# Moving the stores of kept weights from SyncE's DMA queue to ScalarE's in a fused attention and mixture kernel

**Profiler page.** How to read it: one execution, slowest core, us unless ns; L and a number is a source line. 1 busy time by engine, 2 the same in 40 slices (tenths; PEclk the granted TensorE clock), 3 DMA queues, 4 the chain that set the end, 5 groups by cost and what they waited for, 6 DMA issues and landing times.

```text
span 1324.4 us, 22631 instructions
## 1 busy us (share of the span) xinstructions
PE 1306.8 (99%) x8119; PEld 1240.9 (94%) x8119; DVE 878.8 (66%) x1510; ACT 581.0 (44%) x1161; POOL 489.6 (37%) x498
## 2 busy tenths in 40 slices
PE   8999999999999999999999999989999999999998
PEld 7899999999889898989898988989999999999998
DVE  8877587577687666767675757564655656574666
ACT  7875354354535453626263535232332424232242
POOL 6653021404353536363635432322241514224150
PEclk9999999999999999999999999999999999999999
DMA  9723122215486979696969685898686777868735
GB/s 329 243 89 106 47 72 58 95 49 198 165 320 257 353 267 359 228 362 224 387 229 369 249 321 223 290 357 290 226 293 201 276 266 248 285 233 281 237 146 176
DMA packets 134832, 311.31 MB, mean 235 GB/s; under 512 B 8032, under 2 KB 84160, under 8 KB 126528
## 3 DMA queue, kind: packets, MB, share of 16 engines
q1 hardware_dynamic: 134720, 309.82, 65.2%
HBM read 189.16 MB, written 120.64 MB: 234 GB/s over the span
## 4 chain that ended last, share of the span: by engine, by line
PE 79%; DMA 9%; DVE 6%; POOL 3%; issue 1%; ACT 1%; SPq 1%; ACTq 0%; POOLq 0%; DVEq 0%
PE bank L898 38%; PE bank L1007 17%; PE bank L967 11%; PE bank L964 8%; DMA down_raw<-w_down 4%; DMA down_kept<-dsum_hl 2%; DVE up_hl L1716 2%; PE bank L814 2%; PE bank L797 2%; PE bank L781 1%; DMA up_hl<-up_kept 1%; DVE dsum_hl L1745 1%; DMA fast_w<-down_kept 1%; DVE down_hl L1721 1%; POOL dsum L724 1%
## 5 line engine op out<-in xcount | busy, mean ns | idle before, releaser
L898 PE MATMUL bank<-xc_h,up_hl 128*128 128x384 f32 x2240 | 587.9, 336 | 5.7 <-DMA up_hl<-up_kept 2.7
L898 PEld LDWEIGHTS bank<-xc_h,up_hl 128*128 128x128 f32 x2240 | 406.3, 188 | 12.9 <-issue 3.0
L898 PE MATMUL bank<-xc_l,up_hl 128*128 128x384 f32 x1120 | 374.7, 335 | 0.0
L967 PE MATMUL bank<-down_hl,hid_h 128*128 128x512 f32 x768 | 238.0, 391 | 1.7 <-DVE down_hl L1721 1.7
L1007 PE MATMUL bank<-fast_h,fast_w 128*128 128x384 f32 x896 | 234.8, 337 | 0.7 <-DMA fast_w<-down_kept 0.7
L898 PEld LDWEIGHTS bank<-xc_l,up_hl 128*128 128x128 f32 x1120 | 210.3, 188 | 1.4
L967 PEld LDWEIGHTS bank<-down_hl,hid_h 128*128 128x128 f32 x768 | 143.1, 188 | 31.0 <-DVE down_hl L1721 3.6
L1007 PEld LDWEIGHTS bank<-fast_h,fast_w 128*128 128x128 f32 x896 | 163.1, 187 | 1.0 <-DMA fast_w<-down_kept 1.0
L662 POOL TENSOR_TENSOR up_raw<-up_raw 128x256 f32<-128x256 f32 x48 | 45.9, 956 | 293.6 <-DMA up_raw<-w_up 158.9
L1007 PE MATMUL bank<-fast_l,fast_w 128*128 128x384 f32 x448 | 150.9, 337 | 0.0
L967 PE MATMUL bank<-down_hl,hid_l 128*128 128x512 f32 x384 | 149.9, 390 | 0.0
(11 more groups left out here) (160 smaller groups left out, 1773.4 us busy)
## 6 DMA issues: line engine op xcount, KB each, us to landing
up_kept<-up_hl SPq DMA_DIRECT2D x32, 1792.0 KB, 10.1
up_hl<-up_kept SPq DMA_DIRECT2D x32, 1792.0 KB, 9.0
fast_w<-down_kept SPq DMA_DIRECT2D x56, 1024.0 KB, 5.6
down_kept<-dsum_hl SPq DMA_DIRECT2D x32, 1024.0 KB, 5.2
up_raw<-w_up SPq DMA_DIRECT2D x48, 512.0 KB, 5.0
down_raw<-w_down SPq DMA_DIRECT2D x96, 256.0 KB, 3.3
down_kept<-down_hl SPq DMA_DIRECT2D x32, 512.0 KB, 5.2
v_sb<-vw SPq DMA_DIRECT2D x44, 256.0 KB, 4.4
```

Of the source, the lines that this page charges most:

```text
L898: mm = nc.tensor.matmul(ps[:, 0:HALF], a[quad % UP_BUFS][:, w, k, :], b[x][:, k, :], start=(n == 0 and not add), stop=(n == 5), skip_group ...
L967: mm = nc.tensor.matmul(ps[:], x[a][:, t // 3, t % 3 * P:t % 3 * P + P], w[b], start=start, stop=stop)
```

**Timings so far.**

| | before |
|---|---|
| median of 3 runs | 1324.85 us |
| profiled execution: its own time / its span | 1326.15 / 1324.4 us |
| PE busy | 1306.8 us (99%) |
| DVE / ACT / POOL busy | 878.8 / 581.0 / 489.6 us |
| DMA: moved, mean rate | 311.31 MB, 235 GB/s |
| chain of waits | PE 79%, DMA 9%, DVE 6%, POOL 3% |

**Computes.**

```python
def _moe_ref(x, w_in, w_out):                      # 1536 x 512, 512 x 2048, 2048 x 512
    h = x @ w_in
    g = h * (1.0 / (1.0 + np.exp(-h)))
    return (g @ w_out).astype(np.float32)

def _moe2_ref(x, w_gate, w1, w2):                  # 8 experts, 512 x 1024 and 1024 x 512
    logits = x @ w_gate
    P = np.exp(logits - logits.max())
    for _ in range(8):
        P /= P.sum(1, keepdims=True) + 1e-09
        P /= P.sum(0, keepdims=True) + 1e-09
        P *= N / E
    out = np.zeros((N, D), dtype=np.float32)
    for e in range(E):
        h = np.maximum(x @ w1[e], 0.0)
        out += P[:, e:e + 1] * (h @ w2[e])
    return out

def reference(**kwargs):
    x = attention(q, k, v)      # 2 batches, 8 heads, 768 positions, 64 wide; 8 global keys, 96 local ones
    return _moe2_ref(_moe_ref(x, w_in, w_out), w_gate, w1, w2)
```

**Change tried.** Every store of kept weights (`save_up`, `save_pair`, `save_sums`) leaves SyncE's program and is issued by ScalarE at fixed places among its casts and copies. SyncE's order of loads at the passage from stage 11 to stages 12 and later changes: the third load of kept up weights comes earlier, the share loads of the second expert come after three loads of kept down weights, and the fifth and sixth up loads come between the down loads. At the very end, the last quarter of the output's columns is turned, copied and stored in two parts, one by ScalarE and one by VectorE and SyncE.

```diff
@@ SyncE @@
 def next_up(quad):
     sp.wait_ge(up_ready, len(PIECES) * (quad - RAWS + 1))
     if quad < FAST_QUAD:
         load_up(quad)
-    if quad - RAWS >= FIRST_KEPT:
-        save_up(quad - RAWS)
...
                     next_down(tile + 3)
-                    if keep:
-                        save_pair(s, 0)
-                        save_sums(s, 0)
                     next_down(tile + 4)
...
                     next_down(tile + 5)
-                    if keep:
-                        save_pair(s, 1)
                     if s > 0:
                         next_up(quad + 5)
                     if s == FAST - 1:
-                        save_sums(s, 1)
                         load_fast_up(FAST_QUAD)
                         next_down(tile + 6)
                         next_down(tile + 7)
-                        save_pair(s, 2)
-                        save_sums(s, 2)
                         load_fast_up(FAST_QUAD + 1)
+                        load_fast_up(FAST_QUAD + 2)
                     else:
...
                         next_down(tile + 9)
-                    if keep:
-                        save_pair(s, 3)
-                        save_sums(s, 3)
...
                     if s == FAST - 1:
-                        load_fast_up(FAST_QUAD + 2)
                         load_fast_w(0)
-                        load_share(1)
                         load_fast_up(FAST_QUAD + 3)
                         load_fast_w(1)
                         load_fast_w(2)
+                        load_share(1)
...
-                    load_fast_up(quad + 4)
-                    load_fast_up(quad + 5)
+                        load_fast_up(quad + 4)  
+                        load_fast_up(quad + 5)
                     for k in range(7):
                         load_fast_w(7 * e + 3 + k)
+                        if s == FAST and k in (1, 3):
+                            load_fast_up(quad + (4 if k == 1 else 5))
...
-                sp.wait_ge(rows_ready[0], 6)
-                sp.dma_start(out[QB * P:(QB + QB // 2) * P, 3 * P:DM].rearrange("(t p) d -> p t d", p=P),
-                             rows_out[:, 0:QB // 2, 3 * P:DM]).then_inc(stored, 16)
-                sp.wait_ge(stored, 16 * NT + 16)
+                sp.wait_ge(rows_ready[1], 2)
+                sp.dma_start(out[(QB + 2) * P:(QB + 3) * P, 3 * P:DM], rows_out[:, 2, 3 * P:DM]).then_inc(stored, 16)
+                sp.wait_ge(stored, 16 * NT + 32)
@@ TensorE, last_rows @@
-                    for t in range(QB // 2):
+                    for t in range(2):
                         mm = nc.tensor.transpose(g_ps[:, t * P:t * P + P], totals[:, T4, 1, t * P:t * P + P], ident[:])
                     mm.then_inc(rows_turned, 1)
+                    pe.wait_ge(rows_ready[0], 1)
+                    nc.tensor.transpose(a_ps[0][:, 0:P], totals[:, T4, 1, 2 * P:3 * P], ident[:]).then_inc(rows_turned, 1)
@@ ScalarE @@
+                def save_up(quad):
+                    act.wait_ge(up_ready, len(PIECES) * (quad + 1))
+                    act.dma_start(up_kept[quad - FIRST_KEPT], up_hl[quad % UP_BUFS]...).then_inc(up_saved[quad % UP_BUFS], 16)
+                def save_pair(s, p):
+                    e, buf = s - GATE, 2 * p % DOWN_BUFS
+                    act.wait_ge(down_ready, s * FT + 2 * p + 2)
+                    act.dma_start(down_kept[e, :, p, :, 0:2 * P], ...).then_inc(pair_saved[p % 2], 16)
+                    act.dma_start(down_kept[e, :, p, :, 2 * P:6 * P], ...).then_inc(pair_saved[p % 2], 16)
+                def save_sums(s, p):
+                    act.wait_ge(dsum_ready, FT // 2 * (s - GATE) + p + 1)
+                    act.dma_start(down_kept[s - GATE, :, p, :, 6 * P:14 * P], dsum_hl...).then_inc(dsum_saved, 16)
@@ ScalarE, quad_work(s, i) @@
                     keep_u2(s, i)
+                    if s >= GATE:
+                        save_up(quad)
...
                         high_sums(s, 0)
+                    if s > GATE and i == 0:
+                        save_sums(s - 1, 3)
+                    if s >= GATE and i == 2:
+                        save_pair(s, 0)
+                        save_sums(s, 0)
+                    if s >= GATE and i == 3:
+                        save_pair(s, 1)
@@ ScalarE, down_work(s), for j in range(DOWN_BUFS, FT) @@
                             split_down(s * FT + j)
+                        if s >= GATE and j == DOWN_BUFS:
+                            save_sums(s, 1)
                         if s >= GATE and j == DOWN_BUFS + 1:
                             high_sums(s, 2)
+                        if s >= GATE and j == DOWN_BUFS + 2:
+                            save_pair(s, 2)
+                        if s >= GATE and j == DOWN_BUFS + 3:
+                            save_sums(s, 2)
...
                         high_sums(s, 3)
+                        save_pair(s, 3)
@@ ScalarE, copy_rows @@
-                    nc.scalar.copy(rows_out[:, 0:QB // 2, 3 * P:DM], g_ps[:, 0:3 * P]...).then_inc(rows_ready[0], 1)
+                    nc.scalar.copy(rows_out[:, 0:2, 3 * P:DM], g_ps[:, 0:2 * P]...).then_inc(rows_ready[0], 1)
+                    act.wait_ge(rows_ready[0], 6)
+                    act.dma_start(out[QB * P:(QB + 2) * P, 3 * P:DM]..., rows_out[:, 0:2, 3 * P:DM]).then_inc(stored, 16)
@@ VectorE, at the end @@
+                dve.wait_ge(rows_turned, QB + 2)
+                nc.vector.tensor_copy(rows_out[:, 2, 3 * P:DM], a_ps[0][:, 0:P]).then_inc(rows_ready[1], 1)
```

More of the change, by code:

```diff
@@ L473, in next_down @@
                         load_down(tile)
[L475 to L486, removed]
                 def load_fast_up(quad):
@@ L529, in _ @@
                     quad, tile = s * FP, s * FT
-                    keep = s >= GATE
                     if s == 0:
@@ L559, in _ @@
                             next_up(quad + 6 + j)
-                            if keep and j == 0:
-                                save_sums(s, 1)
                             if s + 1 not in turns:
                                 next_down(tile + 6 + j)
-                            if keep and j == 1:
-                                save_pair(s, 2)
-                                save_sums(s, 2)
                         next_down(tile + 9)
-                    if keep:
-                        save_pair(s, 3)
-                        save_sums(s, 3)
                     if s == GATE + 2:
@@ L1358, in fast_quad @@
                     keep_p5(s, i)
+                    if s == FAST and i == 0:
+                        save_sums(s - 1, 3)
                     keep_u2(s, i)
@@ L1377, in copy_rows @@
                     act.wait_ge(rows_turned, QB + 1)
-                    nc.scalar.copy(rows_out[:, 0:QB // 2, 3 * P:DM], g_ps[:, 0:3 * P].rearrange("p (t d) -> p t d", d=P)).then_inc(rows_ready[0], 1)
+                    nc.scalar.copy(rows_out[:, 0:2, 3 * P:DM], g_ps[:, 0:2 * P].rearrange("p (t d) -> p t d", d=P)).then_inc(rows_ready[0], 1)
+                    act.wait_ge(rows_ready[0], 6)
+                    act.dma_start(out[QB * P:(QB + 2) * P, 3 * P:DM].rearrange("(t p) d -> p t d", p=P), rows_out[:, 0:2, 3 * P:DM]).then_inc(stored, 16)
+                def save_up(quad):
+                    act.wait_ge(up_ready, len(PIECES) * (quad + 1))
+                    act.dma_start(up_kept[quad - FIRST_KEPT], up_hl[quad % UP_BUFS][:].rearrange("p c s k f -> p (c s k f)").bitcast(F32)).then_inc(up_saved[quad % UP_BUFS], 16)
+                def save_pair(s, p):
+                    e, buf = s - GATE, 2 * p % DOWN_BUFS
+                    act.wait_ge(down_ready, s * FT + 2 * p + 2)
+                    act.dma_start(down_kept[e, :, p, :, 0:2 * P], down_hl[:, :, buf, 0:2 * P].bitcast(F32)).then_inc(pair_saved[p % 2], 16)
+                    act.dma_start(down_kept[e, :, p, :, 2 * P:6 * P], down_hl[:, :, buf + 1, :].bitcast(F32)).then_inc(pair_saved[p % 2], 16)
+                def save_sums(s, p):
+                    act.wait_ge(dsum_ready, FT // 2 * (s - GATE) + p + 1)
+                    act.dma_start(down_kept[s - GATE, :, p, :, 6 * P:14 * P], dsum_hl[:].rearrange("p c s d -> p c (s d)").bitcast(F32)).then_inc(dsum_saved, 16)
                 def keep_logits():
```

**Forecast.** TensorE, busy 1306.8 of 1324.4 us, was taken to set the time, so only its gaps could yield a gain. 1324.85 - 3.4 (read-back) + 0.5 (ScalarE) - 0.3 (tail) = 1321.6 us, range 1319.5 to 1327.

**Outcome.** Slower: a run takes 1.9% more time than it did.

The changed kernel is slower: 1352.65 us, median of 4 runs (1350.3 to 1354.28), against 1325.77 us (1324.49 to 1328.43) of the kernel before beside it. The ratio is 1.0191, 95% interval 1.0174 to 1.0208. I had forecast 1321.6 us.

What follows compares the result with a forecast made beforehand.

Steps and rivals of the forecast that it cites:

- TensorE's gaps at the read-back: First read-back of kept weights: TensorE's waits of 2.7 us (up) and 0.7 us (down) both go, -3.4 us.
- "+0.5 us in all": ScalarE at an expert's end: issuing stores of sums uses about its 2.19 us in hand; likeliest loss +0.5 us.
- the end of an expert: Place that counts: ScalarE waits 9.02 and 3.82 us for the sums' store, then has 2.19 us before the next product.
- 128 issues of 0.36 us: ScalarE's added store issues: an estimated 46 us spread over 400 us in which it is about half idle.
- the tail would give 0.3 us: Kernel's end: one more small store, issued in parallel by ScalarE, while SyncE still issues four in a row; -0.3 us.
- The way to slower that I named: ScalarE 1 us late to copies in each of seven experts, read-back gain halved: 1330 us; slower overall 0.20.

**Why the prediction was wrong.**

I forecast 1321.6 us from 1324.85: 3.4 us less for two waits at the read-back, 0.3 us less at the tail, 0.5 us more on ScalarE. It took 1352.65 us, ratio 1.0191 (1.0174 to 1.0208).

The main cause: the stores went out at other times, and made two loads late that ScalarE waits for. ScalarE issues a store only when its own order comes to it. The store of an expert's last sums, 1 MB, moved from 3.9 us to 0.9 us ahead of the two loads of down weights of the next expert, and a 1.8 MB up store moved from the expert before to 4.8 us ahead of them. The loads, issued 5.9 us into the expert as before, landed after 5.1 to 6.5 us instead of 2.6 to 4.2. ScalarE waits for them, with a copy that TensorE needs behind that wait: 15.0 us of TensorE's time instead of 1.3. Shown by two kernels with all stores on SyncE in which this store alone was moved: held back to just ahead of the loads it made 1352.4 us (ratio 1.0186), and later still but behind the loads 1324.9 us (ratio 0.9984). In two of seven experts the first of these also issued the loads 3.0 and 3.6 us late; the other five, with 0.4 us, have 11.7 us of waits for the copy all the same.

- That TensorE's gaps at the read-back would go: right. The 2.7 us went. With the new loads and the new tail, and no store moved, the kernel took 1321.65 us, ratio 0.9964. The gain was there and was buried.
- "+0.5 us in all" on ScalarE: this is the step that failed. It priced the issues and one place, the end of an expert, and left out that a store taken into another engine's order flies at another time. The term measured +13.7 us of waits behind the late loads, +2.8 us for copies that stand behind issues, +2.8 us at the last expert of the first half (1.9 for a copy, 0.9 for the split down weights), and an estimated +6.8 us of half clock that began at three of these waits.
- That the end of an expert was the critical place: wrong for seven of the eight experts, behind which TensorE did not wait for the first copy. In the one that I had looked at ScalarE had 4.91 us in hand instead of 2.19. In the last of the first half the mechanism did work: ScalarE issued the third store of sums behind the last down split, it took 16.4 us beside the loads of the read-back, ScalarE waited 16.2 us for it, and TensorE 1.9 us for the copy behind. And with the up stores and the fourth store of sums put back on SyncE, ScalarE waited 12.03 us for the third store there, and the kernel took 1360.4 us.
- That 128 issues of 0.36 us cost nearly nothing: mostly right. 128 small stores at the same places cost about 4 us (ratio 0.9992 against 0.9964). They were not 0.36 us each, however: the third in a row took 1.37 us, and moving three of them behind two copies gave back 5 to 6 us (1346.4 us, ratio 1.0154). They are also spread over some 500 us and not 400: the experts on the first half begin at about 340 us, where I had written 440.
- That the tail would give 0.3 us: right, its last part took 6.5 us instead of 6.8.
- The way to slower that I named, 1 us late for the copies in each of seven experts, had the right kind of loss and a fifth of its size, 1330 us: the lateness was 1.4 to 3.0 us in each of the seven, and I had no term for the clock. I gave slower 0.20. The trace of the kernel before held a sign that should have raised it: TensorE waited for that copy in two experts, 0.9 and 0.4 us, and these were the two whose loads took longest, 4.2 and 3.9 us. So the loads had next to no slack before the change.

The second queue gave the loads nothing here: those on SyncE's queue took 5.2 us beside a store on ScalarE's and 5.3 us behind it on one queue. The Trainium skill says the same under "DMA: Bandwidth & Descriptors", section "Issuing engines are not separate DMA queues": transfers that different engines start run on the same 16 DMA engines and interleave, and only the time to issue them is saved. These runs agree.

The size of the delay fits the bytes: 1 MB at the some 400 GB/s that the DMA view shows while a store flies is an estimated 2.6 us, and the two loads landed 2.5 us later behind it (5.3 instead of 2.8 us). In three experts of the changed kernel they took another 1.3 us, each time with a 16 KB packet of the instruction queue in flight, and these have 8.9 of the 15.0 us of waits; that the packet is the reason was not tested.

What stays open: why some waits of 3 us bring on the lower clock and others don't; whether the instruction packets cause the longer landings beside them; what the loss at the last expert of the first half costs alone; and an order in which ScalarE issues every store as soon as its data is ready was not tried.

**What to carry to other kernels.**

Before a store moves to another engine's program, write down when it will be issued and which loads are issued in the microseconds behind it; a store that nobody waits for soon can go behind a load that an in-order engine waits for (1324.9 us here), where just ahead of it it was dear (1352.4 us). Look at every place where the pattern changes, too, here the last expert of the first half, and not at one typical expert. Price the move by that load's time to landing, not by the time of an issue, and look at what the waiting engine does next for TensorE. When a change has several parts, measure them alone: here two small ones gained 0.36% and the third alone lost 1.9%.

**What the runs showed that I had not expected.**

- One 1 MB store, issued 0.5 us ahead of two loads of 256 KB, made them land after 5.3 us; issued behind them it left them at 3.0 us. Between two kernels that differ in the place of this store in seven experts there are 27 us (1352.4 against 1324.9 us), a part of which, in two experts, is that the first kernel also issued the loads 3.0 and 3.6 us late.
- Short waits of TensorE can be paid twice: right after a wait of 3.0 us the granted clock was at 1.2 instead of 2.4 GHz for 3.4 us. The kernel with 19.1 us of such waits ran at a mean clock of 0.990 and that before at 0.999. The Trainium skill, under "TensorE: Matmul & The Clock Gate", section "Part 1: The HAM clock gate", describes the two levels; these rows agree with it.
- A load of 256 KB landed 1.2 to 1.5 us later when one 16 KB packet of the instruction queue flew beside it: 3.9 and 4.2 us instead of 2.6 to 2.7 in the kernel before, 6.4 to 6.5 instead of 5.1 to 5.2 in the one after, in all 14 places looked at. This is read from two traces; no experiment tested it.
- Putting a culprit back made it worse: with the up stores alone returned to SyncE the kernel went from 1352.65 to 1363.8 us; they were again in flight during the down products, beside the late stores of sums.
